# Order of VectorE's work and size of three weight loads in a fused attention and mixture-of-experts kernel

## The edit

VectorE's list of work for the products is cut finer: a product step becomes two parts (the two multiplications; the addition), a block step becomes two (the copy; the six others), the turn factors four. Between single chunk operations one short part of the products is issued where one is next (`fill`). `go` then catches up with the schedule that held before. Two of the three `excess` operations of a round move ahead of the last products, the third stands among the turn factors. On ScalarE the three whole weights of round 3 become six halves, one in each chunk of the round, and `log_sums(p, 1)` of round 3 comes ahead of `copy_state`.

```diff
-        LOADED = [32 if k in EARLY[3:] else 16 for k in range(2 * NX)]
+        LOADED = [32 if k in EARLY else 16 for k in range(2 * NX)]
...
-                    if p == B - 1 and 2 <= c < 5:
-                        if c == 2:
+                    if p == B - 1:
+                        if c == 0:
                             act.wait_ge(an_ready, DT * B)
-                        load_w(EARLY[c - 2])
+                        load_half(c)
...
                     if p == B - 1 and c == NC - 2:
                         log_sums(p, 0)
+                        log_sums(p, 1)
                     if 0 <= n < NT and has_turn(n):
                         copy_state(n)
-                    if p == B - 1 and c == NC - 2:
-                        log_sums(p, 1)
...
-            parts = [4] + [14] * (BL - 1) + [48] * (NB4 - 1) + [20, 18, 9]
+            NSTEP, NBLK = 2 * (BL - 1), 2 * (NB4 - 1)
+            parts = [4] + [9, 5] * (BL - 1) + [3, 45] * (NB4 - 1) + [20] + [3, 2, 3, 5] + [9]
             ends = np.cumsum(parts)
...
+            def fill(b):
+
+                if 0 < came[b] <= NSTEP + NBLK and parts[came[b]] < 10:
+                    one(b)
+
+            def go(b, x):
+
+                while came[b] < len(parts) and ends[came[b]] <= ends[-1] * x:
+                    one(b)
...
+                    between = p < B
                     if 0 <= n < NT:
                         key_query(n, 0)
+                        if between:
+                            fill(p)
                         weigh(n)
+                        if between:
+                            fill(p)
                         key_query(n, 1)
                         if has_turn(n):
+                            if between:
+                                fill(p)
                             build_turn(n)
                     if p < B - 1 and 1 <= c < 3:
+                        if p:
+                            fill(p)
                         norm2(p + 1, c - 1)
                     if p < B:
-                        parts_in(p, lo, mid)
+                        go(p, mid)
+                    if 0 < p < B and c == NC - 1:
+
+                        if p < B - 1:
+                            excess(p + 1, 0)
+                            excess(p + 1, 1)
+                        else:
+                            one(p)
...
                         apply_mask(n - 1, 0)
+                        if between:
+                            fill(p)
                         apply_mask(n - 1, 1)
                     if n == NT - 1:
                         running_max(pair_at(n))
-                    if p < B - 1:
-                        if c == NC - 1:
-                            for t in range(DT):
+                    if p < B - 1 and c == NC - 1:
+
+                        go(p, ends[NSTEP + NBLK + 1] / ends[-1])
+                        one(p)
+                        for t in range(DT):
+                            if p == 0 or t == DT - 1:
                                 excess(p + 1, t)
+                            one(p)
                     if p < B:
-                        parts_in(p, mid, hi)
+                        go(p, hi)
```

More of the change, by code:

```diff
@@ L345, in _ @@
             act.wait_ge(consts, 2)
-            def load_w(k):
-                src = (w2 if k % 2 else w1)[k // 2].rearrange("p a b -> p (a b)")
-                act.dma_start(wt[k][:], src).then_inc(ld_w[k], 16)
             def load_half(i):
@@ L752, in _, with product_step @@
             step_cols = BL * NC
-            def product_step(b, i):
+            def product_step(b, i, sums):
                 done, e = C_ALL * b + C_INIT + 3 * (i - 1), PL[b % 2]
@@ L759, in product_step, with block_step @@
                 t2 = bass.AP(tt, 2 * tb * NC, [list(tt[:].ap[0]), [tb * NC, 2], [NC, tb], [1, NC]])
[L760 to L768, removed]
-                done, e = C_ALL * b + C_SCAN + 7 * (k - 1), PL[b % 2]
-                dve.wait_ge(chain, done)
-                dve.tensor_copy(pexp[:].rearrange("p c t x i -> p (c t) x i"),
-                                grid(spot(e, BL * k - 1), [HP, 2 * TF], [2, NC], [0, 2])).then_inc(chain, 1)
+                if not sums:
+                    dve.wait_ge(chain, done)
+                    dve.tensor_tensor(t1, grid(spot(e, i), [0, 2], *dims), grid(spot(e, i - 1), [PF, 2], *dims),
+                                      ALU.mult).then_inc(chain, 1)
+                    dve.tensor_tensor(t2, grid(spot(N_, i), [e + PF - N_, 2], *dims),
+                                      grid(spot(e + PF, i - 1), [-PF, 2], *dims), ALU.mult).then_inc(chain, 1)
+                else:
+                    dve.wait_ge(chain, done + 2)
+                    dve.tensor_tensor(grid(spot(e, i), [PF, 2], *dims), t1, t2, ALU.add).then_inc(chain, 1)
+            def block_step(b, k, products):
+                done, e = C_ALL * b + C_SCAN + 7 * (k - 1), PL[b % 2]
+                if not products:
+                    dve.wait_ge(chain, done)
+                    dve.tensor_copy(pexp[:].rearrange("p c t x i -> p (c t) x i"),
+                                    grid(spot(e, BL * k - 1), [HP, 2 * TF], [2, NC], [0, 2])).then_inc(chain, 1)
+                    return
                 pe_ = pexp[:].rearrange("p c t x i -> p c t (x i)")
@@ L793, in square_sums, with turn_factors @@
                 dve.tensor_tensor(m, m, grid(N_ + x, *dims), ALU.add).then_inc(chain, 1)
-            def turn_factors(b):
+            def turn_factors(b, step):
                 done, e = C_ALL * b + C_SUM, PL[b % 2]
                 n1 = NC - 1
-                dve.wait_ge(chain, C_ALL * b + C_BLOCK)
-                if b:
-                    dve.wait_ge(g_stacked, 96 * b)
                 def first(c, both):
@@ L811, in turn_factors @@
                 u1, u2, x = tu[:, 0:2], tu[:, 2:4], tu[:, 4:6]
[L812 to L823, removed]
@@ L824, in turn_factors @@
-                dve.tensor_tensor(gd[:, 1, :, :, 1], u1[:, 0], u2[:, 0], ALU.add).then_inc(chain, 1)
+                if step == 0:
+                    dve.wait_ge(chain, C_ALL * b + C_BLOCK)
+                    dve.tensor_tensor(u1, first(0, True), last(0, 0, PF), ALU.mult).then_inc(chain, 1)
+                    dve.tensor_tensor(u2, first(1, True), last(1, 0, -PF), ALU.mult).then_inc(chain, 1)
+                elif step == 1:
+                    dve.wait_ge(chain, done + 2)
+                    dve.tensor_tensor(x[:, 0], u1[:, 0], u2[:, 0], ALU.subtract).then_inc(chain, 1)
+                    dve.tensor_tensor(x[:, 1], u1[:, 1], u2[:, 1], ALU.add).then_inc(chain, 1)
+                elif step == 2:
+                    dve.wait_ge(chain, done + 4)
+                    dve.tensor_tensor(u1, last(0, 1, 0), x, ALU.mult).then_inc(chain, 1)
+                    dve.tensor_tensor(u2, last(1, 1, 0), tu[:, 5:3:-1], ALU.mult).then_inc(chain, 1)
+                else:
+                    dve.wait_ge(chain, done + 6)
+                    if b:
+                        dve.wait_ge(g_stacked, 96 * b)
+                    dve.tensor_tensor(gd[:, 0, :, :, 0], u1[:, 0], u2[:, 0], ALU.add).then_inc(chain, 1)
+                    dve.tensor_tensor(gd[:, 0, :, :, 1], u1[:, 1], u2[:, 1], ALU.subtract).then_inc(chain, 1)
+                    dve.tensor_tensor(gd[:, 1, :, :, 0], u2[:, 1], u1[:, 1], ALU.subtract).then_inc(chain, 1)
+                    dve.tensor_tensor(gd[:, 1, :, :, 1], u1[:, 0], u2[:, 0], ALU.add).then_inc(chain, 1)
@@ L877, in running_max, with one @@
                 dve.tensor_reduce(least(j), eb[0:SR, j % 2, :], AX_X, ALU.min).then_inc(max_ready, 1)
-            parts = [4] + [14] * (BL - 1) + [48] * (NB4 - 1) + [20, 18, 9]
+            NSTEP, NBLK = 2 * (BL - 1), 2 * (NB4 - 1)
+            parts = [4] + [9, 5] * (BL - 1) + [3, 45] * (NB4 - 1) + [20] + [3, 2, 3, 5] + [9]
             ends = np.cumsum(parts)
-            def part(b, k):
+            came = [0] * B
+            def one(b):
+                k = came[b]
+                came[b] += 1
                 if k == 0:
                     init_products(b)
[L886 to L891, removed]
-                else:
[L893 to L899, removed]
+                elif k <= NSTEP:
+                    product_step(b, (k + 1) // 2, (k - 1) % 2)
+                elif k <= NSTEP + NBLK:
+                    block_step(b, (k - NSTEP + 1) // 2, (k - NSTEP - 1) % 2)
+                elif k == NSTEP + NBLK + 1:
+                    square_sums(b, 0)
+                elif k < NSTEP + NBLK + 6:
+                    turn_factors(b, k - NSTEP - NBLK - 2)
+                else:
+                    square_sums(b, 1)
+            def fill(b):
[4 more added lines that the diff above has]
+                    one(b)
             def shift(p, x):
@@ L919, in _ @@
                     n = (p - 1) * NC + c
-                    lo, mid, hi = [shift(p, (c + x) / NC) for x in (0, 0.5, 1)]
+                    mid, hi = [shift(p, (c + x) / NC) for x in (0.5, 1)]
+                    between = p < B
```

(13 more changed lines are left out.)

## The computation

```python
# attention, per (batch, head), B=4, H=8, S=768, D=48
mag = sqrt(a_re**2 + a_im**2); scale = minimum(mag, 0.999) / (mag + 1e-6)
a = scale * (a_re + 1j * a_im)
for t in range(S):
    state = a[t][:, None] * state + outer(k[t], v[t])     # complex D x D state
    y[t] = q[t] @ real(state)
# soft mixture of experts on x = y as 3072 x 384, E=8 experts of 4 slots, F=1024
logits = x @ phi
d = softmax(logits, over tokens); slots = d.T @ x
slot_out[e] = relu(slots[e] @ w1[e]) @ w2[e]
x = softmax(logits, over slots) @ slot_out
# last part
out = relu(x @ w_in)**2 @ w_out                           # 384 -> 2048 -> 384
```

## The kernel as it stood

| what | before |
|---|---|
| time, median of 3 runs | 630.92 us |
| the profiled execution's own time | 633.8 us |
| its span | 632.1 us |
| PE busy | 515.8 us (82%) |
| DVE busy | 404.8 us (64%) |
| ACT busy | 351.6 us (56%) |
| chain that ended last, share of DVE | 31% |
| chain that ended last, share of PE | 55% |
| `stk<-xout` transfers (SyncE queue), median to landing | 3.5 us |
| whole expert weight (1536 KB) on the ScalarE queue, median to landing | 12.9 us |
| half expert weight (768 KB) on the ScalarE queue, median to landing | 7.3 us |

### One profiled run, no edit

How to read it: one execution, slowest core, us unless ns; L and a number is a source line. 1 busy time by engine, 2 the same in 40 slices (tenths; PEclk the granted TensorE clock), 3 DMA queues, 4 the chain that set the end, 5 groups by cost and what they waited for, 6 DMA issues and landing times.

```text
span 632.1 us, 11738 instructions
## 1 busy us (share of the span) xinstructions
PE 515.8 (82%) x4566; PEld 387.6 (61%) x4566; DVE 404.8 (64%) x660; ACT 351.6 (56%) x596; POOL 138.5 (22%) x120
## 2 busy tenths in 40 slices
PE   1000078995999959969999996999999999999997
PEld 1000046774766746757788642478888888888886
DVE  5699999999999999977453150299633333333332
ACT  5747733788486953347343411387656556565653
POOL 7000000000000000000000000066655555555553
PEclk9999997997999979989999997999999999999999
DMA  7400177575747447795986999300100101010101
GB/s 265 145 5 0 45 177 181 117 147 110 219 103 162 90 95 143 280 244 105 227 242 207 424 429 432 132 2 1 51 0 2 49 1 50 1 51 1 45 6 50
DMA packets 40023, 79.59 MB, mean 126 GB/s; under 512 B 7200, under 2 KB 28832, under 8 KB 38048
## 3 DMA queue, kind: packets, MB, share of 16 engines
q1 hardware_dynamic: 38672, 69.41, 37.9%
q10 hardware_dynamic: 1296, 9.44, 4.2%
HBM read 55.12 MB, written 4.72 MB: 95 GB/s over the span
## 4 chain that ended last, share of the span: by engine, by line
PE 55%; DVE 31%; issue 4%; DMA 4%; ACT 3%; SPq 2%; DVEq 0%
PE ps L1325 10%; PE ps L1321 10%; PE ps L1322 10%; PE ps L1055 6%; DVE tt L761 4%; DVE xout L850 3%; PE ps L1295 3%; DMA stk<-xout 3%; DVE tt L763 3%; DVE big L766 3%; DVE big L736 3%; PE ps L1041 2%; SPq L265 2%; PE ps L1215 2%; DVE asb L871 2%
## 5 line engine op out<-in xcount | busy, mean ns | idle before, releaser
L1020 DVE TENSOR_TENSOR qs<-rs 128x512 f32<-128x512 f32 x96 | 83.0, 864 | 118.5 <-ACT rs L635 118.5
L698 POOL TENSOR_TENSOR hlo<-qs,hhi 128x512 fp32r<-128x512 f32 x96 | 126.3, 1316 | 132.2 <-DVE qs L1020 129.2
L1041 PE MATMUL ps<-ident 128*32 128x512 bf16 x274 | 80.3, 403 | 61.6 <-DVE xout L850 61.6
L1321 PE MATMUL ps<-hhi,who 128*128 128x512 f32 x285 | 111.0, 389 | 0.0
L1322 PE MATMUL ps<-hhi,wlo 128*128 128x512 f32 x285 | 110.9, 389 | 0.0
L635 ACT ACTIVATE rs<-ps 128x512 f32<-128x512 f32 x96 | 57.4, 597 | 82.3 <-PE ps L1295 82.2
L1055 PE MATMUL ps<-stk 112*128 112x224 f32 (+1 forms) x384 | 79.7, 364 | 15.7 <-DMA stk<-xout 15.6
L1055 PEld LDWEIGHTS ps<-stk 112*128 112x128 f32 x384 | 70.9, 202 | 27.2 <-DMA stk<-xout 22.3
L1325 PE MATMUL ps<-hlo,who 128*128 128x512 f32 x285 | 80.5, 391 | 0.1
L690 POOL MEMSET sinz<- 128x768 f32 x1 | 0.7, 737 | 344.5 <-PE ps L1098 344.5
L1041 PEld LDWEIGHTS ps<-ident 128*32 128x32 bf16 x274 | 22.6, 99 | 86.0 <-DVE xout L850 61.9
(11 more groups left out here) (160 smaller groups left out, 818.3 us busy)
## 6 DMA issues: line engine op xcount, KB each, us to landing
stk<-xout SPq DMA_DIRECT2D x144, 128.0 KB, 3.5
wt<-in_w SPq DMA_DIRECT2D x10, 1536.0 KB, 17.5
big<-in_a_all SPq DMA_DIRECT2D x12, 768.0 KB, 5.2
xq<-in_xq SPq DMA_DIRECT2D x24, 384.0 KB, 4.3
vr<-in_v_all SPq DMA_DIRECT2D x24, 192.0 KB, 4.6
wt<-in_w ACTq DMA_DIRECT2D x3, 1536.0 KB, 12.9
wt<-in_w ACTq DMA_DIRECT2D x6, 768.0 KB, 7.3
out<-ost SPq DMA_DIRECT2D x5, 768.0 KB, 3.5
```

The costliest lines, as they stand in the source:

```text
L698: pool.tensor_tensor(hlo[:, i % NHS, :], qs[:, i % NQS, :], hhi[:, i % NHS, :].bitcast(F32), ALU.subtract).then_inc(lo_ready, 1)
L1020: dve.tensor_tensor(qs[:, i % NQS, :], rs[:, i % NQS, :], rs[:, i % NQS, :], ALU.mult).then_inc(sq_ready, 1)
L1041: nc.tensor.matmul(ps[P - SL:P, bank, :], idb[:, 0:SL], idle, start=True, stop=True)
L1321: nc.tensor.matmul(accs[k], wh[k], hi, start=(f == 0), stop=False)
```

## On the chip

Faster: a run takes 0.82% less time than it did.

| what | before | changed |
|---|---|---|
| median of 17 runs | 631.45 us | 626.63 us |
| lowest and highest of these | 628.04, 636.11 | 624.62, 629.23 |
| ratio, 95% interval | | 0.9918 [0.9896, 0.9941] |
| span of the profiled execution | 632.1 us | 624.9 us |
| its own time | 633.8 us | 626.63 us |

The change makes the kernel faster by 0.8%, 4.8 us between the medians. The profiled execution of before lies 2.4 us above its median, so the two traces differ by more (7.2 us) than the kernels do.

The account below looks back on a forecast made before the run. The prediction took VectorE to bound rounds 1 to 3. From 630.9 us it subtracted 5.5 (bubbles), 0.5 (turn factors) and 3 (end of round 3), and added 1.5 for new limits: 623.5 us, range 616.5 to 629.

Parts of the forecast that it names:

- Breaking the dependences: VectorE, rounds 1 to 3: fills between dependent neighbours remove bubbles, some 50 times 0.11 us, 5.5 us saved.
- took off 1.5 us: Allowance against the gain: later restacking and ScalarE's squares may become the limit when rounds get shorter, 1.5 us.
- The second term: End of round 3: half weights leave fewer bytes beside the restacking transfer; up to 3.8 us idle VectorE time vanishes, 3 taken.
- The excess operations among the turn factors: VectorE: turn factors placed among the excess operations may give another 0.5 us.
- The way to the other side: Fills delay second key_query and restacking, six loads disturb round 3; about 1 us lost in 12 chunks, about 636 us; slower 0.06.

## Review

### Why the prediction was right, and where it was not

The forecast was 623.5 us, 7.4 us less, with a chance of 0.60 for over 1% faster and 0.34 for within 1%; measured were 4.8 us less (0.8%) in 17 runs of each kernel and 2.6 us less in a second comparison of 12 runs of each. Direction and range held; the size came out too large, the outcome lay in the class with 0.34, and one of the two main terms was no cause at all. That the range held is in part luck: without the 3 us of that term the forecast's sum is 626.4 us, next to the 626.6 measured, but the traces account for only 2.4 us of gain.

- **The main cause of the measured gain is the new order of the work**: with the weight loads of round 3 taken out of both kernels, three experts' matrices replaced by zeros, the new order still took 628.32 us against 630.59. Over 24 runs of each order, with and without these loads, the means are 2.3 us apart (95% interval 1.4 to 3.2). No run separates the parts of the new order: the fills, the `excess` operations and ScalarE's logarithm that was moved came together. Breaking the dependences pays as forecast. In the traces two independent multiplications of 288 columns start 0.37 us apart, an operation behind the one whose result it needs 0.49 us. The Trainium skill, Vector Engine (DVE) Microarchitecture Reference, section 5.2 Measured stream behaviour on trn2, gives 1.0417 ns a column and about 75 ns an instruction, an estimate of 375 ns here; the trace agrees with 0.37 us for the independent pair, and the page has no figure for the dependent one.
- **The size of that term.** Forecast were 5.5 us over three rounds, 1.8 a round. In round 3 chunks 1 to 3 take 10.30, 10.62 and 9.81 us from one first `key_query` to the next instead of 10.92, 11.25 and 9.91: 1.35 us saved. Chunk 4 then takes 10.19 us instead of 9.00: 1.2 us given back. In the trace of the new order with whole weights the first four chunks of the three rounds take 1.5, 1.4 and 1.4 us less than in the first trace of before. So VectorE's sequence itself lost some 4.2 us, of 5.5 forecast, and part of it came back in chunk 4. Over the traces with the ordinary dummy work (four of the old order, four of the new) round 1 fell from 73.5 to 72.0 us, round 2 stayed (73.2 and 73.4), and round 3 fell from 63.4 to 62.9 when the one trace with the stall is left out. With the 0.4 us won before round 1 that is 2.4 us, close to the 2.6 of the second comparison.
- **Some 1.0 us of these 2.4 is not in the forecast's sum at all: it is TensorE's clock.** In two of the four traces of the old order TensorE waited 2.52 and 1.93 us for the restacking of chunk 3 of round 1, its sixteen score matmuls then took 4.98 and 4.87 us instead of 3.29 at a mean granted clock of 0.72, and round 1 took 74.79 and 74.57 us; in the other two it took 72.31 and 72.24. That alone is 1.2 of the 1.5 us by which round 1 fell in the mean. In the new order chunk 3 begins 2.2 us earlier on VectorE (109.57 instead of 111.77 us), the trace has no wait of TensorE there, and none of its traces loses the clock at that place; one lost it in round 2, which took 73.95 us. Leaving these three rounds out, the new order is worth about 1.4 us in these traces. That is a count over few traces, and how often ordinary executions lose the clock is not known.
- **Who took it back.** The prediction took off 1.5 us in case the restacking or ScalarE became the limit; the step was in the right direction and too small, and it left TensorE's own pace out. "Inside rounds 1 to 3 VectorE bounds the kernel" was read from VectorE's 59.79 busy us of 61 beside TensorE's 53.62, a mean over chunks that differ: in the trace of before VectorE needs up to 13.0 us for a chunk in which it does product steps and 8.7 to 9.9 for one with block steps, TensorE 10.5 for each once it runs without holes. So VectorE saved time where it was the slower one and spent it at the masks of the late chunks (2.2 us of waits in round 1 instead of the 0.6 in the trace of before that kept its clock). Two runs point to it, by their traces more than by their times. With two fills moved behind the second `key_query`, so that the restacking starts earlier, VectorE waited for no mask in round 1, and the three rounds took 206.1 us in the trace where the four traces of the new order have 207.8 to 208.7. The kernel took 625.38 us (0.992 of before), which is not shown to be less than the changed kernel. With about five dummy matmuls fewer per chunk TensorE's 10.5 us became 9.4, and the changed kernel took 623.84 us (0.9918 of before) while the kernel before with the same cut took 632.19 (1.0021). The order then came out at 1.0%, where it was 0.8% and 0.3% in the two comparisons with the full dummy work; the intervals overlap.
- **The second term, 3 us from the weights in halves, failed.** The prediction read a restacking of 8.56 us, scores of 4.98 us behind it and an idle VectorE beside a whole weight in the one trace of before, and took them for the ordinary course. The transfers can be slow beside a whole weight (7.62 us again in another kernel, but at most 4.7 us for the same chunk in the second trace of before), and TensorE's wait for them was 5.02 us in that one trace, 0.70 us in another with whole weights and none in the second trace of before. With nothing but the weights in halves the kernel took 631.16 us, 1.0014 [0.9986, 1.0041] of before, and the kernel before without any load in round 3 630.59, against 630.8 with them. A hint was on the page: the profiled execution took 633.8 us where the median was 630.92, so some 3 us were that execution's own, and its round 3 is the longest of all traces (68.20 us, the others 62.4 to 64.3).
- **The excess operations among the turn factors** were put at 0.5 us; round 1 starts 0.4 us earlier in the mean of the traces, before any fill can have worked.
- **The way to the other side** named the delay of the second `key_query`. The delay is real (2.45 us from the first instead of 1.45, and the scores of chunk 1 of round 1 start 1.4 us later than in the first trace of before), but it cost part of the gain and not 12 us, since a later chunk's restacking still lands before or just as TensorE is free.

What stays open: whether the halves are worth something together with the new order. The new order with whole weights had twelve executions in two groups, 626.5 to 627.4 and 630.4 to 634.5 us, ratio 0.9995 [0.9958, 1.0033]; no trace of a slow one of them exists. Open as well is why the two comparisons give 4.8 and 2.6 us; the two intervals, [0.9896, 0.9941] and [0.9928, 0.9991], overlap only narrowly.

### What to carry to other kernels

A saving on an engine that is busy for 98% of the time is worth only what the next engine's pace leaves: compare the two chunk by chunk, not over the window, and expect it back at the first chunk where the order of the two turns round. When an operation is put into a gap of dependence, first try it behind the operation that another engine or a transfer waits for: here that gave rounds 1.7 to 2.6 us shorter in the trace, though no proven gain in the kernel's time. Before a hole in one trace is priced, hold the profiled execution's own time against the median: 3 us above it means that a stall of that size may be that execution's alone. And when two kernels are compared by traces, look at the granted clock of each stage first: a short wait that costs TensorE its clock in some executions can weigh as much as the saving that one is looking for.

### What the runs showed of the hardware

- After 2.52 us of waiting in round 1, TensorE's sixteen score matmuls took 4.98 us instead of 3.29, with a mean granted clock of 0.72 in that window; after 1.27 us of waiting they took 3.29. Round 1 took 74.79 and 74.57 us in two traces of the old order with this clock loss and 72.31 and 72.24 in two without. The wait's length alone does not tell: after 1.93 us in another trace they took 4.87 us, and after 2.45 us ahead of an earlier chunk 3.29.
- Taking dummy matmuls away did not help the kernel that waits more (632.19 against 631.29 us for before beside it, within the interval). For the kernel that waits less it shortened TensorE's chunk from 10.5 to 9.4 us; its time was 0.9918 of before, no better than the 0.9918 and 0.9959 with the full dummy work.
- Restacking transfers of 128 KB land in 3.5 us in the median. The slowest of the six for chunk 4 of round 3 took 8.6, 7.6 and 4.7 us in three traces with loads of 1536 KB in that round, and 3.9, 4.3 and 4.4 us in three with loads of 768 KB. The median time of the whole kernel did not show it.
